# The front of an attention-and-mixer kernel: identity transposes first, another order of loads and steps

**Trace summary.** The page is one execution under the profiler, slowest core; times in us unless marked ns, Lnnn a source line. Parts: engine busy times, 40 slices in busy tenths (PEclk is TensorE's granted clock), DMA queues, the critical chain, the costliest instruction groups (busy, mean ns, idle before and its releaser), DMA issues.

```text
span 761.7 us, 12480 instructions
## 1 busy us (share of the span) xinstructions
PE 749.4 (98%) x4177; PEld 676.2 (89%) x4177; DVE 552.6 (73%) x865; ACT 386.7 (51%) x702; POOL 266.3 (35%) x278
## 2 busy tenths in 40 slices
PE   7989999999999999999999999999999999999998
PEld 7879999999999898888898889988988989889986
DVE  5688999999999878676678565556955556975554
ACT  5577888888888664443353222344530344423410
POOL 1351332232577512311565212335461244423000
PEclk9999999999999999999999999999999999999999
DMA  8935454453534013422111022111211121241002
GB/s 252 229 96 155 101 121 113 108 125 93 125 96 130 1 57 110 139 83 83 56 56 56 15 74 79 56 56 56 81 31 56 55 56 56 89 161 55 28 29 83
DMA packets 64043, 66.65 MB, mean 87 GB/s; under 512 B 6400, under 2 KB 53824, under 8 KB 64000
## 3 DMA queue, kind: packets, MB, share of 16 engines
q1 hardware_dynamic: 64000, 66.09, 31.2%
HBM read 42.27 MB, written 4.72 MB: 62 GB/s over the span
## 4 chain that ended last, share of the span: by engine, by line
PE 93%; DVE 3%; DMA 1%; ACT 1%; issue 1%; POOL 0%; SPq 0%; ACTq 0%
PE bank L1255 30%; PE bank L1233 25%; PE back L779 8%; PE back L797 4%; PE front L675 4%; PE back L799 4%; PE front L678 4%; PE bank L1159 2%; PE bank L1174 2%; PE bank L1205 2%; PE back L808 1%; PE bank L1185 1%; PE front L699 1%; PE back L737 1%; DMA q_raw<-in_q_dram 1%; PE bank L1128 1%
## 5 line engine op out<-in xcount | busy, mean ns | idle before, releaser
L1395 ACT ACTIVATE qT_hi<-h 128x768 fp32r<-128x768 f32 x52 | 44.0, 846 | 221.8 <-DVE h L1592 168.7
L1255 PE MATMUL bank<-w_hi,kT_hi 128*128 128x512 f32 x336 | 133.2, 396 | 0.0
L1255 PE MATMUL bank<-w_lo,qT_hi 128*128 128x512 f32 x336 | 132.6, 395 | 0.0
L1255 PE MATMUL bank<-w_hi,qT_hi 128*128 128x512 f32 x336 | 131.5, 391 | 0.1
L1233 PE MATMUL bank<-bc_lo,a_hi 128*128 128x384 f32 x364 | 122.5, 337 | 0.0
L1233 PE MATMUL bank<-bc_hi,a_hi 128*128 128x384 f32 x364 | 122.4, 336 | 0.0
L1233 PE MATMUL bank<-bc_hi,a_lo 128*128 128x384 f32 x364 | 121.8, 335 | 0.0
L1592 DVE TENSOR_TENSOR h<-bank,h 128x384 f32<-128x384 f32 x130 | 69.6, 552 | 53.8 <-PE bank L1233 53.6
L1067 POOL TENSOR_TENSOR a_raw<-a_raw 128x256 f32<-128x256 f32 x26 | 24.0, 922 | 235.7 <-DMA a_raw<-in_moe_w_ch_dram 235.7
L1580 DVE SCALAR_TENSOR_TENSOR kT_hi<-h,qT_hi 128x768 fp32r<-128x768 f32 x52 | 63.3, 1216 | 55.0 <-ACT qT_hi L1395 54.8
L531 ACT ACTIVATE pT_hi<-back 128x384 fp32r<-128x384 f32 x192 | 84.2, 496 | 34.5 <-PE back L779 32.5
(11 more groups left out here) (164 smaller groups left out, 1400.2 us busy)
## 6 DMA issues: line engine op xcount, KB each, us to landing
a_raw<-in_moe_w_ch_dram SPq DMA_DIRECT2D x56, 256.0 KB, 3.2
w_raw<-in_moe_w_ch_dram SPq DMA_DIRECT2D x56, 256.0 KB, 2.7
Q<-qT_hi SPq DMA_DIRECT2D x64, 96.0 KB, 2.2
K<-kT_hi SPq DMA_DIRECT2D x64, 96.0 KB, 2.2
q_raw<-in_q_dram SPq DMA_DIRECT2D x8, 384.0 KB, 6.0
k_raw<-in_k_dram SPq DMA_DIRECT2D x8, 384.0 KB, 6.8
Q<-qT_lo SPq DMA_DIRECT2D x32, 96.0 KB, 2.1
K<-kT_lo SPq DMA_DIRECT2D x32, 96.0 KB, 2.1
```

What stands on the lines that cost most here:

```text
L1255: last = nc.tensor.matmul(acc[k][:, :], y[hs_at(n)][:, e, k * P:(k + 1) * P], w[n % 2][:, e, :], start=(start and i == 0), stop=(stop and ...
L1395: nc.scalar.activation(hs_hi[0][:, e, :], h[:, e, :], ACT.Relu).then_inc(hs_hi_made, 1)
```

**Timings so far.**

| what | us |
|---|---|
| median of 3 runs | 764.58 |
| the profiled execution, by its own time | 763.53 |
| span of the profile | 761.7 |
| TensorE busy in the span | 749.4 (98%) |
| VectorE busy in the span | 552.6 (73%) |
| ScalarE busy in the span | 386.7 (51%) |

**Reference program.**

```python
# q, k, v: (2, 8, 768, 64); centroids: (8, 16, 64); all float32
q_n = q / (norm(q) + 1e-06); k_n = k / (norm(k) + 1e-06); c_n = centroids / (norm(centroids) + 1e-06)
q_assign = argmax(einsum('bhsd,hcd->bhsc', q_n, c_n), axis=-1)
k_assign = argmax(einsum('bhsd,hcd->bhsc', k_n, c_n), axis=-1)
mask = q_assign[:, :, :, None] == k_assign[:, :, None, :]
scores = where(mask, scale * q @ k.T, -1e9)
attn = exp(scores - max(scores)); attn = attn / (sum(attn) + 1e-09)
out = attn @ v
# then two mixers: x + token mixing, then x + relu(x @ w1) @ w2
```

**Change tried.** Ten transposes of the identity are put ahead of TensorE's first step. The centroids' load moves from SyncE's queue to ScalarE's. The order of TensorE's steps becomes two transposing steps, the centroids' transpose, and then a transposing step and a product step in turn, the products two places behind; each product step waits for its own tile. VectorE's list follows. The first four loads of the second batch are issued ahead of all head rows. Exp's first, dummy use, which loads its table, moves behind the last tile's high part.

```diff
+WARM = 10
...
-        pe_steps = pairs_T[0][0:1] + [("CENT", 0, 0)] + pairs_T[0][1:]
-        for i in range(LAST):
-            following = list(pairs_T[i + 1])
-            pe_steps += following[0:1] + ([("BACK", i - 1, 0)] if i > 0 else []) + sims[i][0:1]
-            for n in range(1, 4):
-                pe_steps += [following[n], sims[i][n]]
+        T_order = [step for pair in pairs_T for step in pair]
+        sim_order = [step for four in sims for step in four]
+        pe_steps = T_order[0:2] + [("CENT", 0, 0)]
+        for n in range(len(T_order) - 2):
+            pe_steps += [T_order[n + 2], sim_order[n]]
+            if n > 0 and n % 4 == 0:
+                pe_steps += [("BACK", n // 4 - 1, 0)]
         for u in range(2):
-            pe_steps.insert(pe_steps.index(("SB", LAST - 1, 0) if u == 0 else ("SA", LAST - 1, 1)) + 1, ("OHQ", 0, u))
-        pe_steps += [sims[LAST][0], ("BACK", LAST - 1, 0), sims[LAST][1], sims[LAST][2], ("OH", 0, 0), sims[LAST][3],
-                     ("OH", 0, 1), ("S", 0, 0), ("S", 1, 0), ("BACK", LAST, 0)]
+            pe_steps.insert(pe_steps.index(sim_order[9 + u]) + 1, ("OHQ", 0, u))
+        pe_steps += [sims[LAST][2], ("OH", 0, 0), sims[LAST][3], ("OH", 0, 1), ("S", 0, 0), ("S", 1, 0), ("BACK", LAST, 0)]
...
-        dve_steps = T_order[0:1] + [("CENT", 0, 0)] + T_order[1:8]
-        for i in range(LAST - 1):
-            low = T_order[4 * i + 8:4 * i + 12]
-            dve_steps += [low[0], ("BEST", i, 0), ("EQ", i, 0), low[1], low[2], ("FIRST", i, 0), low[3]]
-        dve_steps += [("BEST", LAST - 1, 0), ("EQ", LAST - 1, 0), ("FIRST", LAST - 1, 0), ("MAX", 0, 0), ("MAX", 1, 0),
-                      ("BEST", LAST, 0), ("EQ", LAST, 0)]
+        dve_steps = T_order[0:2] + [("CENT", 0, 0)] + T_order[2:7]
+        for i in range(LAST):
+            low = T_order[4 * i + 7:4 * i + 11]
+            dve_steps += [("BEST", i, 0), ("EQ", i, 0)] + low[0:2] + [("FIRST", i, 0)] + low[2:4]
+        dve_steps += [("MAX", 0, 0), ("MAX", 1, 0), ("BEST", LAST, 0), ("EQ", LAST, 0)]
...
-            for at, (_, i, n) in enumerate(T_order[0:NPAIR]):
+            for _, i, n in T_order[0:NPAIR]:
                 load_raw(i, n)
-                if at == 0:
-                    sp.dma_start(c_raw[:, :], cent.rearrange("h c d -> (h c) d")).then_inc(cent_in, 16)
-            sp.wait_ge(prep_lo, T_place["T", 0, 1])
             for at, (_, i, n) in enumerate(T_order[NPAIR:]):
                 sp.wait_ge(raw_tr, T_place["T", i - PAIRS, n])
                 load_raw(i, n)
-                for row in range(2 * at, 2 * at + 2):
-                    head_row(0, row // 12, row % 12)
-            for row in range(2 * NPAIR, 24):
+                if at == PAIRS - 1:
+                    sp.wait_ge(prep_lo, T_place["T", 0, 1])
+                if at >= PAIRS:
+                    for row in range(2 * (at - PAIRS), 2 * (at - PAIRS) + 2):
+                        head_row(0, row // 12, row % 12)
+            for row in range(2 * PAIRS, 24):
                 head_row(0, row // 12, row % 12)
...
         def scalar(act, mix):
+            nc.scalar.dma_start(c_raw[:, :], cent.rearrange("h c d -> (h c) d")).then_inc(cent_in, 16)
             act.wait_ge(c_sqd, 1)
             nc.scalar.activation(c_st[:, 1:2], c_st[:, 0:1], ACT.Sqrt).then_inc(c_root, 1)
-
             act.wait_ge(zero_ready, 2)
-            nc.scalar.activation(one[:, :], zero[:, :], ACT.Exp).then_inc(one_ready, 1)
...
+                    if (kind, i, u) == T_order[-1]:
+                        nc.scalar.activation(one[:, :], zero[:, :], ACT.Exp).then_inc(one_ready, 1)
...
         def tensor(pe, mix):
             pe.wait_ge(ident_ready, 2)
+            for n in range(WARM):
+                nc.tensor.transpose(back[1][:, 0:P], ident[:, :], ident[:, :])
...
                 if kind in ("SA", "SB"):
 
+                    pe.wait_ge(prep_lo, T_place["T", 2 * i + (kind == "SB"), u])
                     if kind == "SA":
-                        pe.wait_ge(prep_lo, T_place["T", 2 * i + 1, u])
                         if u == 0:
```

More of the change, by code:

```diff
@@ L219, in attention @@
         sims = [[("SA", i, 0), ("SB", i, 0), ("SA", i, 1), ("SB", i, 1)] for i in range(LAST + 1)]
-        pe_steps = pairs_T[0][0:1] + [("CENT", 0, 0)] + pairs_T[0][1:]
-        for i in range(LAST):
-            following = list(pairs_T[i + 1])
-            pe_steps += following[0:1] + ([("BACK", i - 1, 0)] if i > 0 else []) + sims[i][0:1]
-            for n in range(1, 4):
-                pe_steps += [following[n], sims[i][n]]
+        T_order = [step for pair in pairs_T for step in pair]
[5 more added lines that the diff above has]
+                pe_steps += [("BACK", n // 4 - 1, 0)]
         for u in range(2):
-            pe_steps.insert(pe_steps.index(("SB", LAST - 1, 0) if u == 0 else ("SA", LAST - 1, 1)) + 1, ("OHQ", 0, u))
-        pe_steps += [sims[LAST][0], ("BACK", LAST - 1, 0), sims[LAST][1], sims[LAST][2], ("OH", 0, 0), sims[LAST][3],
-                     ("OH", 0, 1), ("S", 0, 0), ("S", 1, 0), ("BACK", LAST, 0)]
-        T_order = [step for pair in pairs_T for step in pair]
+            pe_steps.insert(pe_steps.index(sim_order[9 + u]) + 1, ("OHQ", 0, u))
+        pe_steps += [sims[LAST][2], ("OH", 0, 0), sims[LAST][3], ("OH", 0, 1), ("S", 0, 0), ("S", 1, 0), ("BACK", LAST, 0)]
         T_place = {step: n + 1 for n, step in enumerate(T_order)}
```

**Outcome.** About level: a run takes 0.22% less time than it did.

The changed kernel takes 762.57 us, the median of 20 runs (762.23 to 764.94). The kernel before took 764.49 us beside it, also the median of 20 (763.36 to 767.34). The ratio is 0.9978, with a 95% interval of 0.9971 to 0.9986. That makes about 1.7 us, or 0.2%; the medians are 1.9 us apart. The profiled execution took 762.38 us, its span is 760.4 us; TensorE is busy for 749.3 us of it, against 749.4 us before.

The account below looks back on a forecast made before the run. TensorE was taken to bound the front; from a first product at 8.6 to 9.4 us, 31.4 us of work plus about 1.3 us of stalls end the scores 1.2 to 2.0 us earlier, giving 762.6 us, range 760.6 to 764.6.

Parts of the forecast that it names:

- The first scores were to end 1.2 to 2.0 us earlier: End of the kernel's front: first scores end at 41.3 to 42.1 us instead of 43.3 us, with fewer stalls up to 3 earlier.
- should bring the fast clock forward: Before the first tile: ten identity transposes at about 1.5 to 4 us cost nothing and make TensorE's fast rate begin earlier.
- those loads now lead the head rows: Second-batch loads: issued ahead of the head rows, they remove the 0.51 us stall before the step at 26.23 us.
- 8.6 to 9.4 us: Start of the first centroid product, with third load in hand and centroids split, instead of 11.70 us.
- near 8 us: Third tile's load in the front: it still ends at about this time after the change.
- the first load still lands at 4.04 us: Slow start of the front: first load's landing time in the profile before, with TensorE idle until then.
- 1.3 us of stalls follow: TensorE, first product to first scores: estimated stalls in all, including a transpose around the one-hot steps awaiting VectorE's low part.
- the 1.5 us that the forecast took for stalls before: Kernel before, from 11.70 us: 30.1 us of work remained and ended at 43.3 us, so 1.5 us were stalls.
- two more transposing steps remain: TensorE behind the first product: two more transposing steps than before, so 31.4 us of work instead of 30.1 us.
- the gain at the scores reaches the end: Everything behind the first scores is a chain starting there, so their gain reaches the kernel's end whole.
- Exp's table load fits into idle time: ScalarE: loading Exp's table later only moves that load into the engine's idle time.
- The slower way: Head rows, queued behind the loads, land late; first scores wait 3 to 4 us, giving 767 us; chance of slower 0.06.

**Why the time came out, and which of its reasons held.**

The forecast was 762.6 us, the measured median 762.57 us. The sum came out; what it gave the parts of the change did not. That the two agree to 0.03 us is luck. The first scores were to end 1.2 to 2.0 us earlier, which from 764.58 us makes 762.6 to 763.4 us, and the forecast took the lower end. In the profiles they ended 1.50 us earlier, the time fell by 1.15 us (763.53 to 762.38 us), and the medians lie 1.9 us apart. The gain is small beside the 1 to 5 us over which the runs of one kernel spread.

**The main cause** is that the centroids' load left SyncE's queue, in a front where no wait for a load of the second batch takes the earlier start back. With that one load put back into SyncE's queue and all else as changed, the kernel takes 764.40 us instead of 762.57 us, a ratio of 0.9995 (0.9983 to 1.0007) to the kernel before: the gain is gone. (The changed kernel has 0.9971 to 0.9986, so the intervals just touch.) Of the four parts that were taken out singly it was the only one whose loss showed: without the identity transposes the kernel takes 762.61 us, with the old order of steps 762.59 us, with the head rows back among the loads 763.05 us. The fifth part, the late load of Exp's table, was never taken out. Moving the load does three things in the traces. The second tile's load is issued 0.5 us earlier, so that TensorE turns the second tile straight behind the first, where it waits 0.72 us otherwise; the centroids are in at 3.39 us instead of 4.15 us; and the slow first steps are over sooner. In the profiled execution with the load put back the first product started 0.64 us later, and it and the two steps behind it took 1.97 us more, as they ran at the slow rate. That was one of the longer executions of that kernel. Seven of its 12 have spans of 762.2 us or more, against two of the changed kernel's 20; the other five (760.3 to 760.9 us) are as short as the changed kernel's usual ones (760.0 to 761.0 us). So what the load's place changes is how often an execution is long. That the reason each time is a late fast rate, and that TensorE's wait of 0.72 us for its second tile brings it about, fits the one trace and is not shown.

**Alone this load's move (with the late Exp table) brings nothing**, 764.32 us. In the old order TensorE waits 0.51 us near 25.5 us for a tile of the second batch, and 0.35 us near 37 us behind Exp's late table load. The wait for the tile goes if either the loads lead the head rows or the products stand two places behind, which moves the demand for that tile from 26.23 to 28.60 us. Either can therefore be taken out of the changed kernel. Neither brings a measurable gain by itself: 763.79 us for the loads (0.9980 to 1.0003), 764.60 us for the order (0.9984 to 1.0007).

**Wrong: the identity transposes "should bring the fast clock forward", as a source of the gain.** In the profiled execution of the changed kernel the fast rate did begin at about 7 us instead of 11.7 us. But without these transposes only the third tile turns slowly (1.49 us instead of 0.82 us), and that time lies inside the wait for the centroids, which shrinks from 1.74 to 1.00 us; the first product starts at 9.87 instead of 9.67 us, 0.16 us of which is the first load's landing. Added alone to the kernel before, they gave 764.01 us against 764.11 us. The Trainium skill, "TensorE: Matmul & The Clock Gate", Part 1, says that the slow clock is the default and that activity releases it, and that one kernel's count of slow matmuls differs from run to run. The traces agree with the first: TensorE did nothing before the first tile at 4.04 us, and its first five transposing steps ran slowly. For the second there is one trace of each kernel and no more; between kernels, with the same ten transposes in front, the fast rate began at about 7 us in the changed kernel and at about 14.6 us with the centroids' load put back.

**Right, but not needed: the wait of 0.51 us for a load goes because "those loads now lead the head rows".** With those loads put ahead of the rows in the kernel before, and nothing else changed, the wait is gone. It stays away too when the rows are put back among them in the changed kernel, because the new order of steps asks for that tile later.

**Right in kind, short in size: the first product starts at "8.6 to 9.4 us".** It started at 9.67 us. The forecast let it start once the third tile was in and the centroids split, but took the split's end from the old order. The third tile, which was to be in near 8 us, was turned from 7.12 us on and held nothing up. In the new order TensorE, ScalarE and VectorE do the second tile ahead of the centroids; VectorE finishes the split at about 9.5 us. With the centroids' steps put back behind the first tile the first product starts at 8.62 us and the kernel takes 761.49 us in five runs (0.9950 to 0.9976), so this placement costs the change about 1.1 us.

**Mis-sized: the first load still lands at 4.04 us, and 1.3 us of stalls follow.** The first tile starts at 4.42 us where the next load is issued right behind the first one; with the centroids between them it starts at 4.01 us. TensorE was idle for 0.7 us behind the first product, not for 1.3 us. The stalls are the forecast ones, transposes that wait for VectorE's low parts (0.54 and 0.18 us), but such waits stood there before too (0.42 and 0.18 us), and of the 1.5 us that the forecast took for stalls before, 0.4 us was the slow end of the last transposing step. The late start and the fewer stalls cancelled, and the scores ended at 41.81 us, within the forecast 41.3 to 42.1 us.

**Right: two more transposing steps remain, the gain at the scores reaches the end, Exp's table load fits into idle time.** The two steps cost 1.31 us. In ten of eleven profiles the time behind the first scores was 720.1 to 720.7 us; of the changed kernel's 1.50 us, 0.35 us was lost there. ScalarE's table load of 1.28 us at 37.47 us makes TensorE wait for nothing in the new order, though in the old one it costs 0.35 us. The slower way, scores waiting for late head rows, did not occur.

**Open:** whether the identity transposes make long executions rarer. Without them 4 of 12 runs took 763.8 us or more, with them 2 of 20, which is too few to tell. Nor is the share of the gain that each part carries settled, as the parts do not add up singly.

**What to carry to other kernels.**

Take parts out of a combined change before you credit one of them: a part that shows nothing alone may be the one the whole hangs on, and the most striking one in the profile may be idle. A small transfer ahead of large ones in one queue costs its issue time on every load behind it, and here moving it paid only where the later waits for loads had been removed too. And when products stand waiting for a small operand, let every engine on its chain serve it before the next big tile: that order was worth 1.1 us more, in five runs. Look at the single runs as well as at the median: here a change of place altered how often an execution was long and not how short one can be.

**What the runs showed of the hardware.**

- The fast rate of TensorE began anywhere from about 5.5 us (with the head rows put back among the loads) to about 16 us (with the new order of steps alone). The granted clock in the page reads 1.00 even where transposes take 417 to 421 ns instead of 273 ns (4 to 11.6 us of the kernel before), so durations have to be read. Only after it had risen and fallen again did the records show it, 0.54 from 9.5 to 13 us, behind a wait of 1.62 us.
- The Trainium skill, "DMA: Bandwidth & Descriptors", section "Issuing engines are not separate DMA queues", says that starting transfers from several engines saves only the sequencer's time to issue them, which is usually small beside the transfer. The traces agree: the second tile's load is issued 0.5 us earlier, against 3.6 us from issue to landing of the first load. For this kernel those 0.5 us still mattered, as its gain was gone with that queue put back.
- With two loads of 384 KB issued back to back from SyncE, and the centroids' 32 KB from ScalarE at the same time, the first landed about 0.4 us later than with the centroids' load issued between them: TensorE starts on it at 4.42 to 4.62 us in six profiles, and at 3.90 to 4.12 us in the five others. Which of the two differences does it was not tested.
